# Causal scores and inner outputs in quarters, with v as a block diagonal, in a gated scan and two MLPs

### Which function is being tuned?

```python
for t in range(S):
    ar, ai = (a_re_n[:, :, t, :, None], a_im_n[:, :, t, :, None])
    new_re = ar * S_re - ai * S_im
    new_im = ar * S_im + ai * S_re
    kv = np.einsum('bhd,bhe->bhde', k[:, :, t], v[:, :, t])
    S_re, S_im = (new_re + kv, new_im)
    y[:, :, t] = np.einsum('bhd,bhde->bhe', q[:, :, t], S_re)
...
h = np.maximum(xt @ w_tok1, 0.0) @ w_tok2
u = x + h.transpose(0, 2, 1)
h2 = np.maximum(u @ w_ch1, 0.0) @ w_ch2
...
ch = np.maximum(xn @ w_ch1, 0.0) @ w_ch2
```

### Which lines change?

The causal square of a head has 128 keys by 128 queries. The late queries (the last 64) are now scored against all 128 keys, head by head (8 matmuls of 128 keys by 64 queries). The early queries (the first 64) are scored against the first 64 keys alone, and two heads are put side by side, one in partitions 0 to 63 and the other in 64 to 127 (8 matmuls of 64 by 64). The mask is applied to 128 x 512 and 128 x 256 elements instead of twice 128 x 512. For the early outputs one matmul serves two heads: its moving operand is a new input `v_pairs`, 128 x 96 for a pair of heads, the v of one head in the upper left and of the other in the lower right, with zeros elsewhere, loaded by a DMA of its own for each tile. The late inner outputs stay at one matmul a head, and those from the state at two. The first half of `outputs` now waits for both masks. In the last tile of a batch k is no longer turned nor copied, as no state follows.

```diff
-        masked = scratch[:, 7 * UW + H * D2:7 * UW + H * D2 + H * P]
+        masked_late = scratch[:, 7 * UW + H * D2:7 * UW + H * D2 + H * PH]
+        masked_early = scratch[:, 7 * UW + H * D2 + H * PH:7 * UW + H * D2 + (H + HB) * PH]
...
+        v_pairs_early = [pair_room[:, 12 * PW - SC * D - C:12 * PW - SC * D], hidden_room[:, 2 * NHID * HALF - C:2 * NHID * HALF],
+                         pair_room[:, 6 * PW:6 * PW + C], pair_room[:, 6 * PW + C:6 * PW + 2 * C]]
...
+            def load_v_pairs(n):
+                if n >= TILES:
+                    return
+                before = max((i for i in range(n) if v_slot(i) == v_slot(n)), default=None)
+                if before is not None:
+                    sp.wait_ge(outputs_ready, 2 * (before + 1))
+                    sp.wait_ge(chunk_states, links(before + 1))
+                sp.dma_start(v_pairs_of(n), v_pairs[n]).then_inc(loaded_v_pairs[v_slot(n)], 16)
...
             lay_rows(0, 1)
+            load_v_pairs(0)
             lay_rows(1, 0)
             lay_rows(1, 1)
+            load_v_pairs(1)
             lay_rows(2, 0)
             lay_rows(2, 1)
+            load_v_pairs(2)
             load_qk(2)
             lay_rows(3, 0)
+            lay_rows(3, 1)
+            load_v_pairs(3)
             load_v(4)
-            lay_rows(3, 1)
+            load_v_pairs(4)
             load_a(4)
...
+            nc.gpsimd.tensor_copy(causal_early[0:PH, :], causal[0:PH, 0:PH]).then_inc(causal_ready, 1)
+            pool.wait_ge(causal_ready, 1)
+            nc.gpsimd.tensor_copy(causal_early[PH:P, :], causal[PH:P, PH:P]).then_inc(causal_ready, 1)
...
             def keep_khat(n, part):
-                act.wait_ge(k_turned, 2 * n + part + 1)
+                if ends_batch(n):
+                    return
+                act.wait_ge(k_turned, 2 * links(n) + part + 1)
                 nc.scalar.activation(khat[:, part * HB * D2:(part + 1) * HB * D2], turned[:, 0:HB * D2], ACT.Copy).then_inc(khat_kept, 1)
...
             def mask(n, part):
                 if n:
-                    dve.wait_ge(outputs_ready, 2 * n + part - 1)
+                    dve.wait_ge(outputs_ready, 2 * n)
+                elif part:
+                    dve.wait_ge(causal_ready, 2)
                 dve.wait_ge(scores_ready, 2 * n + part + 1)
-                nc.vector.tensor_tensor(masked[:, part * 512:(part + 1) * 512].rearrange("p (h t) -> p h t", h=HB),
-                                        scored(n, part)[:, :].rearrange("p (h t) -> p h t", h=HB),
-                                        causal[:, :].unsqueeze(1).to_broadcast([P, HB, P]), ALU.mult).then_inc(scores_masked, 1)
+                out, blocks_of, keep_of = ((masked_early, HB, causal_early[:, :]) if part else (masked_late, H, causal[:, PH:P]))
+                nc.vector.tensor_tensor(out.rearrange("p (h t) -> p h t", t=PH),
+                                        scored(n, part)[:, 0:blocks_of * PH].rearrange("p (h t) -> p h t", t=PH),
+                                        keep_of.unsqueeze(1).to_broadcast([P, blocks_of, PH]), ALU.mult).then_inc(scores_masked, 1)
...
             def turn_k(n, part):
                 if part == 0:
                     wait_rows(pe, n)
+                if ends_batch(n):
+                    return
                 if n or part:
-                    pe.wait_ge(khat_kept, 2 * n + part)
+                    pe.wait_ge(khat_kept, 2 * links(n) + part)
                 for g in range(HB):
                     last = nc.tensor.transpose(turned[:, g * D2:(g + 1) * D2], rows_of(n)[:, part * HB + g, P:2 * P], ident[0:D2, 0:D2])
                 last.then_inc(k_turned, 1)
...
                     pe.wait_ge(state_sums, links(n))
-                for g in range(HB):
-                    last = nc.tensor.matmul(scored(n, part)[:, g * P:(g + 1) * P], rows_of(n)[:, part * HB + g, P:2 * P],
-                                            rows_of(n)[:, part * HB + g, 0:P], start=True, stop=True)
+                if part == 0:
+                    for h in range(H):
+                        last = nc.tensor.matmul(scored(n, 0)[:, h * PH:(h + 1) * PH], rows_of(n)[:, h, P:2 * P], rows_of(n)[:, h, PH:P], start=True, stop=True)
+                else:
+                    for h in range(H):
+                        lo = h % 2 * PH
+                        last = nc.tensor.matmul(scored(n, 1)[lo:lo + PH, h // 2 * PH:(h // 2 + 1) * PH], rows_of(n)[:, h, P:P + PH], rows_of(n)[:, h, 0:PH],
+                                                start=True, stop=True)
                 last.then_inc(scores_ready, 1)
 
             def v_head(n, h):
                 return v_t[:, v_slot(n), h * D:(h + 1) * D]
 
             def outputs(n, part):
+                linked = n % NT > 0
                 if part == 0:
-                    pe.wait_ge(loaded_v[v_slot(n)], 16 * sum(v_slot(i) == v_slot(n) for i in range(n + 1)))
+                    pe.wait_ge(loaded_v[v_slot(n)], 16 * v_use(n))
+                    pe.wait_ge(loaded_v_pairs[v_slot(n)], 16 * v_use(n))
                     if n:
                         pe.wait_ge(x_kept, n)
-                    if n % NT:
+                    if linked:
                         pe.wait_ge(states_decayed, links(n))
-                pe.wait_ge(scores_masked, 2 * n + part + 1)
-                for h in range(part * HB, (part + 1) * HB):
+                    pe.wait_ge(scores_masked, 2 * n + 2)
+
+                def early_inner(g):
+                    return nc.tensor.matmul(y_ps[0:PH, g * PAIR:(g + 1) * PAIR], masked_early[:, g * PH:(g + 1) * PH], v_pairs_of(n)[:, g * PAIR:(g + 1) * PAIR],
+                                            start=g == 0, stop=not linked, skip_group_check=True)
+
+                def late_inner(h):
+                    return nc.tensor.matmul(y_ps[PH:P, h * D:(h + 1) * D], masked_late[:, h * PH:(h + 1) * PH], v_head(n, h),
+                                            start=h == 0, stop=not linked, skip_group_check=True)
+
+                def from_state(h, lo):
                     cols = slice(h * D, (h + 1) * D)
-                    for lo in range(0, P, P // 2):
-                        last = nc.tensor.matmul(y_ps[lo:lo + P // 2, cols], masked[:, h * P + lo:h * P + lo + P // 2], v_head(n, h),
-                                                start=True, stop=n % NT == 0)
-                    if n % NT:
-                        for lo in range(0, P, P // 2):
-                            last = nc.tensor.matmul(y_ps[lo:lo + P // 2, cols], rows_of(n)[:, h, lo:lo + P // 2], state[:, n % 2, cols],
-                                                    start=False, stop=True)
+                    return nc.tensor.matmul(y_ps[lo:lo + PH, cols], rows_of(n)[:, h, lo:lo + PH], state[:, n % 2, cols], start=False, stop=True, skip_group_check=True)
+
+                for g in range(part * HB // 2, (part + 1) * HB // 2):
+                    early_inner(g)
+                    late_inner(2 * g)
+                    if linked:
+                        from_state(2 * g, 0)
+                    last = late_inner(2 * g + 1)
+                    if linked:
+                        from_state(2 * g + 1, 0)
+                        from_state(2 * g, PH)
+                        last = from_state(2 * g + 1, PH)
                 last.then_inc(outputs_ready, 1)
...
+def _by_time_pairs(np, x):
+    b, h, t, d = x.shape
+    tiles = x.reshape(b, h // 2, 2, t // P, P, d)[:, :, :, :, :P // 2, :]
+    out = np.zeros((b, t // P, 2, P // 2, h // 2, 2, d), x.dtype)
+    for i in range(2):
+        out[:, :, i, :, :, i, :] = tiles[:, :, i].transpose(0, 2, 3, 1, 4)
+    return out.reshape(b * t // P, P, -1)
```

More of the change, by code:

```diff
@@ L17, in gated_scan_mixer_mlp_kernel @@
 def gated_scan_mixer_mlp_kernel(nc, q, k, v, a_re, a_im, w_tok1, w_tok2, w_ch1, w_ch2, g_ln, w2_ch1, w2_ch2,
-                                a_pairs, qk_pairs, a_rows, qk_rows, re_rows, v_cols, y_slow, x2_kept_dram, out):
+                                a_pairs, qk_pairs, a_rows, qk_rows, re_rows, v_cols, v_pairs, y_slow, x2_kept_dram, out):
     B, H, T, D = q.shape
@@ L37, in gated_scan_mixer_mlp_kernel @@
     GROUP = P // 4
+    PH = P // 2
+    PAIR = 2 * D
     NHID = 3
@@ L84, in gated_scan_mixer_mlp_kernel @@
         causal = alloc(ctx, "causal", [P, P])
+        causal_early = alloc(ctx, "causal_early", [P, PH])
         keep = alloc(ctx, "keep", [P, UW])
@@ L106, in gated_scan_mixer_mlp_kernel @@
         a_ctx = ExitStack()
-        scratch = alloc(a_ctx, "scratch", [P, 7 * UW + H * D2 + H * P])
+        scratch = alloc(a_ctx, "scratch", [P, 7 * UW + H * D2 + (H + HB) * PH])
         a_t = alloc(a_ctx, "a_t", [P, 2, 2, UW])
@@ L192, in v_slot, with v_pairs_of, v_use @@
             return n % 4 if n < NT else n % 2
+        def v_pairs_of(n):
+            return v_pairs_early[v_slot(n)] if n < NT else v_t[:, 2 + v_slot(n), :]
+        def v_use(n):
+            return sum(v_slot(i) == v_slot(n) for i in range(n + 1))
         def rows_of(n):
```

(21 more changed lines are left out.)

### Where does the old version spend its time?

One profiled execution on the slowest core, in us unless ns is written; L12 is line 12 of the kernel. 1 busy time (PEld: TensorE's weight loads), 2 busy tenths in 40 slices (PEclk: granted clock), 3 DMA queues, 4 the chain that ended last, 5 costly groups with the idle time before them and its releaser, 6 DMA issues.

```text
span 851.4 us, 16507 instructions
## 1 busy us (share of the span) xinstructions
PE 814.2 (96%) x6906; PEld 796.2 (94%) x6906; DVE 472.1 (55%) x811; ACT 418.6 (49%) x758; POOL 26.5 (3%) x39
## 2 busy tenths in 40 slices
PE   0499999999999999999999999999999999999998
PEld 0398899999999999999999999999999999999998
DVE  7989988877676878667724542442133223312122
ACT  8989988777477766676742422321112111211111
POOL 1011000000010000000000000000000000000000
PEclk9999999999999999999999999999999999999999
DMA  9747543343223324122317100000020001000000
GB/s 352 258 142 228 168 147 102 108 138 113 66 78 111 113 84 140 58 85 67 106 27 250 56 1 1 1 1 28 1 84 1 29 29 56 28 1 28 1 28 29
DMA packets 46701, 71.16 MB, mean 84 GB/s; under 512 B 5024, under 2 KB 38048, under 8 KB 46112
## 3 DMA queue, kind: packets, MB, share of 16 engines
q1 hardware_dynamic: 46624, 70.09, 25.8%
HBM read 42.86 MB, written 8.26 MB: 60 GB/s over the span
## 4 chain that ended last, share of the span: by engine, by line
PE 93%; ACT 3%; DVE 1%; DMA 1%; issue 1%; SPq 0%; DVEq 0%; ACTq 0%
PE bank L380 26%; PE bank L382 25%; PE bank L381 25%; PE bank L1688 5%; PE bank L1706 3%; PE bank L1710 2%; PE bank L1676 2%; PE bank L1668 2%; PE bank L1723 2%; PE bank L1783 1%; PE bank L1856 1%; DMA plain_ch<-in_a_pairs_dram 1%; ACT L685 0%; ACT plain_ch L696 0%; DVE turned_x L1408 0%
## 5 line engine op out<-in xcount | busy, mean ns | idle before, releaser
L855 ACT ACTIVATE hidden<-bank 128x384 fp32r<-128x384 f32 x192 | 94.1, 490 | 343.5 <-PE bank L382 343.5
L1329 DVE SCALAR_TENSOR_TENSOR hidden<-bank,hidden 128x384 fp32r<-128x384 f32 x192 | 106.1, 553 | 255.0 <-ACT hidden L855 255.0
L380 PE MATMUL bank<-ch,hidden 128*128 128x384 f32 x576 | 192.7, 335 | 0.1
L382 PE MATMUL bank<-ch,hidden 128*128 128x384 f32 x576 | 192.7, 335 | 0.0
L381 PE MATMUL bank<-ch,hidden 128*128 128x384 f32 x576 | 192.4, 334 | 0.0
L380 PEld LDWEIGHTS bank<-ch,hidden 128*128 128x128 f32 x576 | 108.1, 188 | 0.9 <-DVE hidden L1329 0.5
L382 PEld LDWEIGHTS bank<-ch,hidden 128*128 128x128 f32 x576 | 108.1, 188 | 0.0
L381 PEld LDWEIGHTS bank<-ch,hidden 128*128 128x128 f32 x576 | 108.1, 188 | 0.0
L380 PE MATMUL bank<-turned_x,ch 128*128 128x384 f32 x288 | 102.4, 356 | 0.3 <-DVE hidden L1329 0.3
L382 PE MATMUL bank<-turned_x,ch 128*128 128x384 f32 x288 | 96.9, 337 | 0.0
L381 PE MATMUL bank<-turned_x,ch 128*128 128x384 f32 x288 | 96.7, 336 | 0.0
(11 more groups left out here) (182 smaller groups left out, 1430.1 us busy)
## 6 DMA issues: line engine op xcount, KB each, us to landing
rows<-hats SPq DMA_DIRECT2D x120, 128.5 KB, 2.5
a_t<-in_a_rows_dram SPq DMA_DIRECT2D x18, 384.0 KB, 4.2
qk_t<-in_qk_rows_dram SPq DMA_DIRECT2D x18, 384.0 KB, 3.9
v_t<-in_v_cols_dram SPq DMA_DIRECT2D x24, 192.0 KB, 3.8
plain_ch<-in_moe_w_ch_dram SPq DMA_DIRECT2D x6, 768.0 KB, 6.2
out_dram<-x_u SPq DMA_DIRECT2D x24, 192.0 KB, 2.0
x_kept_dram<-x_u SPq DMA_DIRECT2D x18, 192.0 KB, 2.8
x_u<-x_kept_dram SPq DMA_DIRECT2D x18, 192.0 KB, 3.0
```

Source lines behind the costliest of these rows:

```text
L380: nc.tensor.matmul(ps, lhs_h, rhs_h, start=first, stop=False, skip_group_check=True)
L382: return nc.tensor.matmul(ps, lhs_l, rhs_h, start=False, stop=final, skip_group_check=True)
L855: nc.scalar.activation(hid_h[:, m % NHID, :], hid_ps[m % 2][:, 0:HALF], ACT.Relu).then_inc(hidden_rounded, 1)
L1329: nc.vector.scalar_tensor_tensor(out=hid_l[:, m % NHID, :], in0=hid_ps[m % 2][:, 0:HALF], scalar=0.0, in1=hid_h[:, m % NHID, :].bitcast(F3 ...
```

### How fast was the old version?

| | |
|---|---|
| median of three runs | 852.69 us (852.49 to 853.71) |
| the profiled execution | 853.21 us, its span 851.4 us |
| TensorE (PE) busy | 814.2 us, 96% of the span, 6,906 matmul records |
| VectorE (DVE) busy | 472.1 us, 55% |
| ScalarE (ACT) busy | 418.6 us, 49% |
| GpSimd (POOL) busy | 26.5 us, 3% |
| mean DMA rate | 84 GB/s; in the first three fortieths of the span 352, 258 and 142 GB/s |
| TensorE's granted clock | 9 in every fortieth of the span, which is full |

### What happened to the run time?

The kernel now needs 1.8% more time.

| | before | after |
|---|---|---|
| median | 852.59 us (852.06 to 853.71) | 868.03 us (865.47 to 869.79) |
| span of the profiled execution | 851.4 us | 868.1 us |
| its time | 853.21 us | 869.79 us |
| PE busy | 814.2 us, 6,906 records | 830.6 us, 7,066 records |
| VectorE busy | 472.1 us | 465.8 us |

By the medians, of four runs each, the change makes the kernel 15.4 us slower; the ratio is 1.0175, its 95% interval 1.0164 to 1.0187. The four runs of the kernel after lie wide apart: 865.47 and 867.41 us at a mean granted clock of 1.00, and 868.65 and 869.79 us at 0.998. The last is the profiled one. In it the granted clock fell to 0.50, the lower of the two levels (1.2 GHz), from 107.4 to 110.8 us, where the kernel before had 1.00; TensorE had been busy in 2.88 of the 3.4 us ahead of that.

The account below looks back on a forecast made before the run. The prediction took TensorE's pitch from record to record to bound the kernel. Scores 5.8, outputs 3.2, turns 2.0 and first six tiles 1 sum to 12.0 us saved, of which it took 11: 841.7 us, between 837 and 848.

Parts of the forecast that it names:

- TensorE sets the time: In the whole kernel: TensorE holds 93% of the chain that ended last, so its pitch from record to record counts.
- Scores: In 18 threaded tiles: late records at 55 ns and early at 30 ns, 0.32 us less a tile, 5.8 us saved.
- Early scores: In a threaded tile: 16 early score records at 30 ns each take 0.48 us.
- Outputs: In 18 tiles: 14 records instead of 16 for two heads, 0.18 us less a tile, 3.2 us saved.
- Turns: In three threaded last tiles: dropping the turns of k, 0.66 us a tile, saves 2.0 us.
- The first six tiles: They have fillers and wait in places for other engines; of about 3 us saved on PE, 1 us counts.
- The loads of v_pairs: In the first tiles: the added loads delay the rows, a part of the slower case at about 855 us.
- The way to slower that was named: Late records near 83 ns, early scores not overlapping, added loads delaying first tiles: about 855 us; slower by over 0.2%: 0.04.

### Why was the prediction wrong?

It said 841.7 us, between 837 and 848, and faster with a chance of 0.92. The kernel took 868.03 us, 15.4 us more than the 852.59 before. Below, a pitch is the time from one start to the next on TensorE, a place is a group of columns of its array with the partitions of the result that belong to it, and the turns are the transposes of k.

**The main cause.** A score matmul in plain float32 that loads 128 columns of k costs 105 to 108 ns a record whether 128 or 64 columns of q stream behind it. The change halved the streamed columns of the late scores and kept the load, so they cost 1.73 us a tile, as much as the full square did (1.68 us), and the early scores were added whole, 0.61 us and 0.09 us more behind the turns: 0.75 us a tile, 18 us over 24 tiles. The turns left out gave 2.7 us back. 18.0 - 2.7 is 15.3 us, against 15.4 by the medians. That it fits to 0.1 us is luck: the four runs of the changed kernel go from 865.47 to 869.79 us, and the two of them at a granted clock of 1.00, the full one, are 13 to 15 us above the kernel before. In the kernel before, each score matmul cut in two by queries and nothing else changed, the time rose to 895.38 us: half a stream costs a whole one. In the changed kernel, with the late scores loaded as two matmuls of 64 keys instead of one of 128, it fell from 868.03 to 854.18 us.

**TensorE sets the time: right.** It holds 94% of the chain after, 93% before, and the summed pitches of scores, outputs and turns account for 15.6 of the 16.7 us between the two profiled executions.

**Scores: the step that failed.** The prediction took 17 ns for 32 loaded columns and 30 ns for 64, extended the line to 55 ns for 128, and counted 1.36 us a tile where 2.43 us came out. Of this the late scores make 0.85 us, 0.88 counted and 1.73 measured. The prediction counted 5.8 us less for the scores and 18.0 more came: 23.8 of the 26.3 us by which it was off; the outputs, below, are another 3.2, and the small terms all but cancel. The two points were no base for that line. Both came from matmuls that go round places of the array, three of 32 columns and two of 64, and overlap; in a small kernel with blocks of one shape each, 64 loaded columns cost 61 ns a record on one place and 32 on two in turn. With 128 loaded columns a record cost 110 ns there; that it has no second place to overlap with is the reading that fits, and was not tested apart. The prediction had a row for a load of 128 columns behind a shorter stream, the turns at 83 ns with 96 streamed, and used it only as the way to the other side. Even that price was too low: the record of a transpose is cheaper than that of a plain float32 matmul with the same load, 83 against 108 ns, and why stays open.

**Early scores: short by 0.2 us a tile.** Their 30 ns a record was nearly right (29 ns beyond a fixed part), but entering and leaving work of 64 columns from work of 128 costs a fixed time, 0.26 us in this kernel and 0.37 us a round where it was measured by itself. The prediction had no term for it. It is also why the version that makes all of its scores by matmuls of 64 loaded and 64 streamed columns didn't beat the kernel before (854.18 us, though it had the turns out, worth 2.7 us): its narrow records alone, 48 a tile at 29 ns, would be 1.4 us against 1.68.

**Outputs: counted at 3.2 us, worth nothing.** With the new outputs alone the kernel took 852.84 us, ratio 1.0002. The prediction took two records fewer a pair of heads as time saved. But the wide matmul relieves only the place of partitions 0 to 63. The place of partitions 64 to 127 still gets four matmuls a pair, and in the trace its eight records fill 0.47 us at 58 ns each without a gap, as in the kernel before, where a pair took 0.47 us as well; it is the one that sets the time.

**Turns: right in kind, a little low.** 2.0 us were counted for the three threaded batches and a part of 1 us for the first; left out alone they brought 2.7 us (ratio 0.9974, between 1.4 and 3.1 us by the interval), the first batch included.

**The first six tiles: wrong sign.** They were thought to hide most of the 3 us that TensorE saves there. It had more work instead, and that came through: the first tile that is threaded through the MLP started at 104.80 instead of 101.06 us, 0.7 us of it from the longer wait for the first `hats`.

**The loads of v_pairs: not the cause.** Without them the changed kernel took 866.53 us, all runs at the full clock; the changed kernel's two runs at the full clock average 866.4.

**The way to slower that was named** (855 us) had its sign right, and named the pitch of the late records, but at too low a price: 83 ns where 108 came, and without the fixed cost of the change in width. It also let the added loads delay the first tiles, which the run without them doesn't show.

### What carries over to other kernels?

Price a small plain float32 matmul by the larger of its loaded and its streamed columns, sum that for each place by itself, and take the place with the most; cutting the streamed side below the loaded one saves nothing. Never extend a pitch measured on matmuls that take turns between places to one that fills the array: look for a row of the same width. Count a fixed few tenths of a microsecond each time the stream goes from full width to narrow and back, and when two small matmuls are merged, look first whether their place is the one that sets the time. Compare the granted clocks of two executions before a difference of a microsecond or two is explained.

### What did the runs show of the hardware?

A plain float32 record costs 110 ns with 128 loaded columns for N = 64, 96 and 128 streamed, and 212 ns for N = 256; work on two places of 64 columns overlaps (61 ns down to 32 ns a record), and in the outputs the fuller of two places ran without a gap, 58 ns a record, while the other had less to do; a transpose with 128 loaded columns comes every 83 ns; and going from 128 columns to 64 and back costs 0.37 us a round for any number of narrow matmuls from 2 to 32.
